# Reordering the loads of an attention stage: weights in halves, values two turns behind

### What does this kernel compute?

```python
# attention: 4 batches, 8 heads, 512 local and 32 global tokens, head size 64
out_g = softmax(scale * q_g @ k_all.T) @ v_all
s_ll  = where(abs(i - j) <= 32, scale * q_l @ k_l.T, -1e9)
out_l = softmax(concat([scale * q_l @ k_g.T, s_ll])) @ concat([v_g, v_l])
x = concat([out_g, out_l])              # as 2304 tokens x 512
# soft mixture of experts: 8 experts of 4 slots, w1 512x1024, w2 1024x512 each
logits = x @ phi
slot_in = softmax(logits, over tokens).T @ x
slot_out[e] = relu(slot_in[e] @ w1[e]) @ w2[e]
x = softmax(logits, over slots) @ slot_out
# feed-forward layer: w_in 512x2048, w_out 2048x512
h = relu(x @ w_in); y = (h * h) @ w_out
```

### What was edited?

In the issue list of SyncE, each turn u of the loop now issues keys and queries of unit u, then (turns 1 to 14) half of a weight, 1 MB, and then the values of unit u-2. Before, it was keys and queries of unit u, then the values of unit u-1, then, at turns 3, 5, ..., 15, a whole weight of 2 MB. As a weight of the first seven now comes as two loads, TensorE waits for a count of 32 instead of 16 on it.

```diff
+            def weight_half(p, i):
+                half = (4 if p[0] == "w1" else 8) // 2
+                sp.dma_start(w_sb[p][:, half * i:half * (i + 1), :],
+                             t[p[0]][p[1], 128 * half * i:128 * half * (i + 1), :]
+                             .rearrange("(c p) f -> p c f", p=128)).then_inc(l_w[p], 16)
+
             for u in range(NU + 2):
                 if u < NU:
                     queries_keys(u)
...
-                if 1 <= u <= NU:
-                    values(u - 1)
-                if (i := turn_of(u, 3, 2, NEARLY)) is not None:
-                    weight(pieces[i])
+                if 1 <= u <= 2 * NEARLY:
+                    weight_half(pieces[(u - 1) // 2], (u - 1) % 2)
+                if u >= 2:
+                    values(u - 2)
...
-                                pe.wait_ge(l_w[p], 16 * (NC if p == pieces[11] else 1))
+                                pe.wait_ge(l_w[p], 16 * (NC if p == pieces[11] else 2 if p in pieces[:NEARLY] else 1))
...
-                            pe.wait_ge(l_w[p], 16)
+                            pe.wait_ge(l_w[p], 32 if p in pieces[:NEARLY] else 16)
```

### Where does the old version spend its time?

How to read it: one execution, slowest core, us unless ns; L and a number is a source line. 1 busy time by engine, 2 the same in 40 slices (tenths; PEclk the granted TensorE clock), 3 DMA queues, 4 the chain that set the end, 5 groups by cost and what they waited for, 6 DMA issues and landing times.

```text
span 436.5 us, 10577 instructions
## 1 busy us (share of the span) xinstructions
PE 371.1 (85%) x4502; PEld 274.3 (63%) x4517; DVE 197.8 (45%) x431; ACT 183.8 (42%) x527; POOL 12.5 (3%) x21
## 2 busy tenths in 40 slices
PE   2598687688588578996587899999999999999997
PEld 1376465465355463331265688888888888888885
DVE  0266556356356344430365634444535344434433
ACT  0786555357455110110666643443443443443432
POOL 1100100001000000000000000000000000000000
PEclk9999999699999865999979999999999999999999
DMA  8929959695895695799970000010101010000101
GB/s 280 413 100 350 389 216 337 252 358 213 281 358 146 197 406 197 274 391 387 386 261 0 2 16 33 0 50 0 49 2 48 2 38 11 26 24 2 48 0 72
DMA packets 27390, 72.17 MB, mean 165 GB/s; under 512 B 2128, under 2 KB 2384, under 8 KB 27344
## 3 DMA queue, kind: packets, MB, share of 16 engines
q1 hardware_dynamic: 27344, 71.51, 44.6%
HBM read 67.04 MB, written 4.46 MB: 164 GB/s over the span
## 4 chain that ended last, share of the span: by engine, by line
PE 77%; DMA 7%; issue 7%; ACT 4%; DVE 4%; SPq 1%; ACTq 0%; DVEq 0%
PE bank L589 14%; PE bank L590 14%; PE bank L591 14%; PE bank L303 4%; PE bank L313 4%; PE bank L479 4%; DMA w_in<-w_in 4%; PE bank L327 3%; PE bank L566 3%; PE bank L352 2%; DMA q_sb<-qT 2%; PE bank L379 2%; PE bank L340 2%; PE bank L507 2%; PE bank L297 1%
## 5 line engine op out<-in xcount | busy, mean ns | idle before, releaser
L589 PE MATMUL bank<-w_hi,h_hi 128*128 128x512 f32 x272 | 107.9, 397 | 5.6 <-DVE h_lo L956 5.6
L590 PE MATMUL bank<-w_lo,h_hi 128*128 128x512 f32 x272 | 106.7, 392 | 0.0
L591 PE MATMUL bank<-w_hi,h_lo 128*128 128x512 f32 x272 | 106.6, 392 | 0.0
L706 ACT ACTIVATE relu_sb<-bank 128x512 f32<-128x512 f32 (+1 forms) x72 | 41.3, 574 | 106.6 <-PE bank L566 106.5
L954 DVE CAST h_hi<-sq_sb 128x512 fp32r<-128x512 f32 (+1 forms) x72 | 29.7, 412 | 112.0 <-ACT sq_sb L710 112.0
L589 PEld LDWEIGHTS bank<-w_hi,h_hi 128*128 128x128 f32 x272 | 51.5, 189 | 14.9 <-DVE h_lo L956 6.5
L591 PEld LDWEIGHTS bank<-w_hi,h_lo 128*128 128x128 f32 x272 | 51.3, 189 | 11.1
L590 PEld LDWEIGHTS bank<-w_lo,h_hi 128*128 128x128 f32 x272 | 51.8, 190 | 8.2
L956 DVE TENSOR_TENSOR h_lo<-sq_sb,h_hi 128x512 fp32r<-128x512 f32 (+1 forms) x72 | 47.7, 663 | 2.5
L608 ACT ACTIVATE p_sb<-bank,stat 128x128 f32<-128x128 f32 x128 | 45.9, 389 | 0.0
L710 ACT ACTIVATE sq_sb<-relu_sb 128x512 f32<-128x512 f32 (+1 forms) x72 | 43.8, 609 | 2.3
(11 more groups left out here) (133 smaller groups left out, 352.6 us busy)
## 6 DMA issues: line engine op xcount, KB each, us to landing
w<-w SPq DMA_DIRECT2D x11, 2048.0 KB, 13.0
v_sb<-v SPq DMA_DIRECT2D x16, 896.0 KB, 6.7
w<-w SPq DMA_DIRECT2D x8, 1024.0 KB, 11.0
k_sb<-kT SPq DMA_DIRECT2D x16, 336.0 KB, 6.8
y<-y_sb SPq DMA_DIRECT2D x17, 256.0 KB, 2.0
q_sb<-qT SPq DMA_DIRECT2D x16, 256.0 KB, 6.1
w_raw<-w_out SPq DMA_DIRECT2D x4, 1024.0 KB, 14.8
w_in<-w_in SPq DMA_DIRECT2D x4, 1024.0 KB, 14.9
```

The lines of the kernel that those rows point to most:

```text
L589: pe.matmul(y[:], hh, wh, start=(f == 0), stop=False, skip_group_check=True)
L590: pe.matmul(y[:], hh, wl, start=False, stop=False, skip_group_check=True)
L591: ins = pe.matmul(y[:], hl, wh, start=False, stop=(f == 15), skip_group_check=True)
L706: act.activation(relu_sb[j % 2][:, 0:2 * w], bank[4 + j % 3][:, 0:2 * w], ACT.Relu).then_inc(s_relu, 1)
```

### How long did it take before?

| what | value |
| --- | --- |
| time, median of 3 runs | 433.82 us (433.02 to 434.97) |
| profiled execution, its time | 438.34 us |
| span of the profiled execution | 436.5 us |
| TensorE (PE) matmuls busy | 371.1 us, 85% of the span |
| VectorE / ScalarE busy | 197.8 us / 183.8 us |
| chain that ended last | PE 77%, DMA 7%, issue 7%, ACT 4%, DVE 4% |
| main load queue | 71.51 MB, 44.6% of the 16 DMA engines' span |

### What happened to the run time?

Change in run time: +1.2%.

| | before | after |
| --- | --- | --- |
| time, median of 4 runs | 434.06 us (433.02 to 434.97) | 440.66 us (437.01 to 442.15) |
| profiled execution, its time | 438.34 us | 437.01 us |
| ratio after / before, 95% interval | | 1.0115 (1.0064 to 1.0166) |

The kernel after is slower, by 1.15%. Measured twice more, on two chips, it was slower again: 440.35 against 437.65 us (ratio 1.0105, 1.0032 to 1.0177) and 439.89 against 435.96 us (1.0079, 1.0004 to 1.0155). Executions of one and the same kernel lie far apart here (the kernel before took 427.74 to 443.95 us in 29 runs on one chip), and the ratios use only the executions within 1.5% of the fastest one of their kernel, so a ratio need not be the quotient of the two medians.

A forecast was written before the change was run, and what follows sets the result against it. The prediction took TensorE to set the pace, held up by the single in-order load queue. Its terms, -1.2 - 1.5 - 0.5 + 1.2 = -2.0 us, gave 431.8 us, range 426.0 to 436.5.

The forecast's parts named there:

- Weights from 24 to 32 us: Early attention loop, load engines 0.17 busy before: weights moving in were charged 1.2 us of new waits for instruction code.
- One weight less from 102 to 119 us: Late attention loop: about 1 MB less to load, over 3 us of transfer, of which 1.5 us counted as gain.
- Query waits: Attention loop: 2.4 us in two TensorE waits for late queries should vanish; code waits take back half, gain 1.2 us.
- No weights from 119 us: Last turns of the attention loop: this stretch loses all its weight loads, counted as 0.5 us of gain.
- Behind the attention: After the attention: the chain runs on through TensorE and later loads, so it just shifts along, with no term of its own.
- The way to the slower side that the forecast named: Start and later: weights ahead of values make code waits as long as the two of 6.6 us; about 437 us, chance 0.22.

### Why was the prediction wrong?

The forecast was 431.8 us, a gain of 2.0 us; measured were 440.66 us against 434.06 us (ratio 1.0115, 1.0064 to 1.0166).

The main cause: the change moves weight traffic out of the last turns of the attention loop into 24 to 36 us, where the load engines had been nearly idle (DMA share 0.17 from 24 to 32.2 us before, full after). There it makes two blocks of TensorE's instruction code late: TensorE stands still in the middle of a group of matmuls that has its data, once in the scores of unit 3 (a unit is a pair of heads of one batch) and once in the first gpv (the matmuls of the global tokens on the values). In three traces of the kernel after these two waits are 1.60 and 2.98 us, 1.95 and 2.98 us, 1.56 and 2.71 us, at the same two matmuls; in the kernel before they are not there. Behind the second, TensorE's clock is at 0.55 of full in the first of these traces, where before it was at 1.00. From the first matmul of the scores of unit 3 to that of unit 4, the stretch with both waits, the kernel before takes 6.69 us and the kernel after 13.08, 13.41 and 12.70 us: 6.0 to 6.7 us lost in this one place. The last turns, which the change empties (DMA share 0.72 before, 0.35 after, from 119 to 137 us), had little to give back: code waits of 0.41 and 0.49 us in the trace of before.

Two runs carry this. Adding 4 MB of loads to that early stretch of the kernel before, with all else in its old order, made the same two waits (2.48 and 2.98 us) and cost 5.4 us of the medians (440.54 against 435.13 us, ratio 1.0122, 1.0079 to 1.0165). Issuing the half weights from the fourth on two turns later, so that none goes out in time for that stretch and the last turns have weights again, brought the kernel after to 436.73 us, where before took 437.65 us (ratio 0.9992, 0.9921 to 1.0063) and the kernel after, on the same chip, 440.35 us (1.0105, 1.0032 to 1.0177). That kernel keeps the halves and the values two turns behind, so neither of them by itself is the loss.

Term by term:

- Weights from 24 to 32 us (forecast 1.2 us of loss). This is the step that failed. The mechanism, code that comes late while loads run, was named, but its size was set at 1.2 us, where the stretch loses 6.0 to 6.7 us: 4.3 to 4.9 us in the two waits, and 1.7 to 1.8 us that go with the slow clock, which was not in the sum at all. The trace of before held the price: the two code waits that the forecast itself counts, 6.6 us together, are 3.08 and 3.54 us under a full queue, and two blocks fall into the new burst.
- One weight less from 102 to 119 us (forecast 1.5 us of gain). This term failed too. The wait meant, 3.08 us in a gpv, became 0.89, 2.81 and 2.36 us in three traces, but a new code wait of 3.00, 2.60 and 2.25 us stands ahead of it, in the `pv` near 105 us. From the first matmul of the scores of unit 11 to that of unit 14 before takes 27.16 us, after 27.43, 30.39 and 27.00 us: no gain. Why the new wait comes there wasn't tried.
- Query waits (forecast: the 2.4 us vanish, half is taken back). They did vanish: no wait for a query load is left in the kernel after, nor among the larger waits of the kernel with the values two turns behind alone. What is taken back wasn't measured by itself.
- No weights from 119 us (forecast 0.5 us of gain). The waits of 0.41 and 0.49 us are gone from the first trace; right. Just behind that stretch, in the last gpv, the trace of before lost 5.00 us in one code wait, and after 0.62, 2.06 and 2.26 us in its three. The forecast had no term for this, and whether it belongs to the change is open: the trace of before is of an execution 4.3 us over the median of its kernel, and the kernel with the values two turns behind alone, its weights in their old turns, lost only 0.89 us there.
- Behind the attention, a plain shift along was forecast. From the first matmuls on w_in to the 33rd matmul of the last layer's first kind, the kernel after needs 44.2, 44.3 and 44.1 us in three traces, the kernel before 42.5 us in one, at a clock of 0.85, 0.88 and 0.85 against 0.92. But the kernel with the halves moved to later turns, which is level with before, needs 43.9 us, and that with the values two turns behind alone 43.8 us in its fastest execution. So this difference is not shown to be part of the loss.

The way to the slower side that the forecast named, code waits at the start and later as long as two that together took 6.6 us, giving about 437 us, is what came at the start, and more of it; it got a chance of 0.22.

What stays open is whether the early stretch is special. With the two half weights put off to about 32 us only, the early waits fell to 1.33 and 0.79 us, but the kernel took 439.64 us against 435.13 us of before (ratio 1.0042, 0.9993 to 1.0091), which doesn't show the loss gone. And leaving out 2 MB of weights either early or in the middle of the loop gave back 4.1 or 5.2 us of the medians, about the same, which the ratios (1.0073 and 1.0060, with 1.0079 for the kernel after) don't confirm. So the rival that weight traffic costs about as much in the other busy turns is not ruled out. It would not change the account of the change, which puts its traffic into the early stretch. The values two turns behind, alone, gave 439.96 us in four runs between 432.64 and 442.37 us, which decides nothing.

### What carries over to other kernels?

This kernel, with its 4,502 matmuls, streams its code by the same DMA engines as its data, so a stretch in which loads seem free, because the engines are idle and the data isn't yet needed, can be what keeps the code on time. Before moving loads into such a stretch, look at what a code wait costs where the queue is full (here up to 5 us each), and count the block borders that the moved burst will cover, with the slow clock that may follow. Then compare the time between two fixed marks, as from one unit's scores to the next: with executions that differ by over 3%, that shows a cost which the whole time nearly hides.

### What did the runs show of the hardware?

- TensorE's code comes in packets of 16 KB, and the waits for it stand at fixed matmuls: the 42nd of the 64 score matmuls of unit 3 and the 32nd of the first gpv, 126 matmuls further (a matmul and a weight load each), in every trace that has them. The Trainium skill, "Runtime: NRT & Kernel Launch", section "Instruction fetch mechanics", gives refills of 16 KiB, 256 instructions each, by the sequencer's own DMA queue, and agrees in that. In the same section the Trainium skill calls the cost "mostly hidden"; here it is hidden where the load queue is idle (the packet at 28.7 to 29.9 us, no wait), and is up to 5.00 us under load, in the trace of before.
- No code packet started between 28.3 and 32.1 us while 1.53 MB of loads went through, and TensorE stood still for 2.98 us: here code was not served ahead of loads that were queued. If the block was asked for at the border at 28.3 us, which is inferred, it waited at least 3.8 us for its turn.
- TensorE's clock fell behind the wait of 2.98 us: 0.55 from 34.7 to 38.5 us, so that this wait cost more than its length. Behind the wait of 1.60 us ahead of it, it stayed at 1.00 (24 to 34 us).
- One kernel's time varies by over 3% between executions on one chip (427.74 to 443.95 us for the kernel before); single traces of the same kernel differ in the length of the code waits at the same border (0.89, 2.81 and 2.36 us).
